# Row sums in four column tiles and rest maxima in three equal pieces of keys, in pooled attention with a channel mix

**Profile.** How to read it: one execution, slowest core, us unless ns; L and a number is a source line. 1 busy time by engine, 2 the same in 40 slices (tenths; PEclk the granted TensorE clock), 3 DMA queues, 4 the chain that set the end, 5 groups by cost and what they waited for, 6 DMA issues and landing times.

```text
span 785.4 us, 17104 instructions
## 1 busy us (share of the span) xinstructions
PE 775.5 (99%) x6333; PEld 647.5 (82%) x6333; DVE 637.3 (81%) x993; ACT 448.3 (57%) x1050; POOL 449.4 (57%) x357
## 2 busy tenths in 40 slices
PE   7999999999999999999999999999999999999998
PEld 5777777787778777777878999899989898999897
DVE  6887888888988889888787888988778888776655
ACT  4676668677778666787944455543355544333431
POOL 3799999999999999998794113311212431131100
PEclk9999999999999999999999999999999999999999
DMA  8676766686666776534412544123355121512212
GB/s 185 144 174 139 155 138 148 151 181 150 136 136 143 159 180 137 122 84 126 112 54 68 134 119 124 55 84 128 87 151 156 55 67 54 175 55 68 62 32 81
DMA packets 119122, 92.47 MB, mean 118 GB/s; under 512 B 78400, under 2 KB 100736, under 8 KB 115456
## 3 DMA queue, kind: packets, MB, share of 16 engines
q1 hardware_dynamic: 118880, 91.32, 47.2%
q10 hardware_dynamic: 160, 0.07, 0.0%
HBM read 78.09 MB, written 13.27 MB: 116 GB/s over the span
## 4 chain that ended last, share of the span: by engine, by line
PE 94%; DVE 4%; issue 1%; ACT 1%; DMA 1%; ACTq 0%; DVEq 0%
PE banks L1453 25%; PE banks L1442 21%; PE banks L839 17%; PE banks L828 15%; PE banks L772 5%; PE banks L826 4%; PE banks L1420 2%; PE banks L855 2%; DVE pm L1175 2%; PE banks L780 1%; DVE acc_end L1121 1%; DMA q_in_rows<-in_q_dram 1%; PE banks L790 0%; PE banks L805 0%; DVE kT L1150 0%
## 5 line engine op out<-in xcount | busy, mean ns | idle before, releaser
L670 POOL TENSOR_TENSOR acc<-acc,pT 128x576 f32<-128x576 f32 x160 | 235.1, 1470 | 23.5 <-POOL acc L670 0.4
L1031 ACT ACTIVATE pT<-banks 128x576 f32<-128x576 f32 x288 | 171.9, 660 | 75.9 <-PE banks L826 70.8
L1453 PE MATMUL banks<-w2f,hT 128*128 128x512 f32 x858 | 213.2, 393 | 0.0
L1453 PEld LDWEIGHTS banks<-w2f,hT 128*128 128x128 f32 x858 | 159.8, 188 | 29.2
L1175 DVE TENSOR_REDUCE pm<-banks 128x2 f32<-128x1024 f32 x128 | 153.5, 1222 | 37.0 <-PE banks L772 35.0
L828 PE MATMUL banks<-qT,kT 64*128 64x288 f32 x1728 | 163.0, 299 | 2.4 <-DVE pm L1175 1.1
L1531 ACT ACTIVATE hT<-mid 128x384 fp32r<-128x384 f32 x88 | 46.1, 524 | 180.5 <-DVE mid L1598 179.9
L828 PEld LDWEIGHTS banks<-qT,kT 64*128 64x128 f32 x1728 | 133.5, 184 | 17.9 <-DVE pm L1175 6.7
L839 PE MATMUL banks<-pT,vn 128*64 128x288 f32 x1152 | 145.9, 407 | 0.0
L447 POOL TENSOR_TENSOR w_sums<-w_stage 128x256 f32<-128x256 f32 x22 | 17.4, 793 | 222.4 <-DMA w_stage<-in_moe_w_ch_dram 222.4
L1598 DVE TENSOR_TENSOR mid<-banks,mid 128x384 f32<-128x384 f32 x154 | 85.5, 555 | 56.8 <-PE banks L1442 51.5
(11 more groups left out here) (133 smaller groups left out, 931.4 us busy)
## 6 DMA issues: line engine op xcount, KB each, us to landing
q_in_rows<-in_q_dram SPq DMA_DIRECT2D x56, 284.0 KB, 4.9
k_in_rows<-in_k_dram SPq DMA_DIRECT2D x56, 284.0 KB, 5.3
w_stage<-in_moe_w_ch_dram SPq DMA_DIRECT2D x24, 512.0 KB, 4.3
w_stage<-in_moe_w_ch_dram SPq DMA_DIRECT2D x48, 256.0 KB, 2.7
vn<-in_v_dram SPq DMA_DIRECT2D x16, 576.0 KB, 4.3
tokens<-xn SPq DMA_DIRECT2D x18, 256.0 KB, 2.6
token_sums<-tokens SPq DMA_DIRECT2D x72, 64.0 KB, 2.6
out_dram<-x SPq DMA_DIRECT2D x15, 256.0 KB, 3.5
```

What stands on the lines that cost most here:

```text
L670: nc.gpsimd.tensor_tensor(total, pT[:, h % 2, 0] if kt == 1 else total, pT[:, h % 2, kt], ALU.add).then_inc(chained, 1)
L1031: nc.scalar.activation(pT[:, h % 2, kt], pair_banks("S", n)[:, :, 0:HW], ACT.Exp, scale=SCALE).then_inc(exp_done, 1)
L1453: last = nc.tensor.matmul(banks[:, k % 2 * (CT // 2) + kk], hT[:, k, a, tokens], w2f[:, (2 * u + k // 2) % 4, b], start=p == 0 and k < 2 a ...
```

**Starting point.**

| | before |
|---|---|
| time, median of 3 | 787.1 us (787.05 to 787.2) |
| span of the profiled execution | 785.4 us |
| TensorE busy | 775.5 us (99%) |
| VectorE busy | 637.3 us (81%) |
| GpSimd busy | 449.4 us (57%) |
| ScalarE busy | 448.3 us (57%) |
| chain of waits, by engine | PE 94%, DVE 4% |
| row-sum products, line 855, in that chain | 2% |
| stretch 130 to 250 us | PE busy 119.89 of 120.00 us, DVE 102.82, POOL 112.39, ACT 88.05 |
| stretch 250 to 389 us | PE busy 137.38 of 139.00 us, DVE 119.52, POOL 124.91, ACT 107.70 |

**Reference program.**

```python
q_pool = q.reshape(B, H, S // 2, 2, D).mean(axis=3)          # 4, 8, 576, 64
scores = scale * np.matmul(q_pool, k.transpose(0, 1, 3, 2))  # 576 queries x 1152 keys
scores = scores - np.max(scores, axis=-1, keepdims=True)
attn = np.exp(scores)
attn = attn / (np.sum(attn, axis=-1, keepdims=True) + 1e-09)
out = np.matmul(attn, v)
```

**Modification.** The ones that "Z" multiplies with get 32 columns instead of 64. Each head's two halves of 288 queries go to a column tile of their own, so "Z" writes four groups of 32 partitions, and its pieces are ordered so that four products of similar width follow each other. The two halves of a row sum are joined where the sums are taken: a reduce over two columns in place of an addition of 1e-9, which the copy of the sums now brings in as a bias. "Z" stands behind the second value product at a pair's end instead of ahead of it. The rest maxima are made from three pieces of 384 keys instead of 512, 512 and 128.

```diff
+    THIRD = SEQ // 3
     PAIR_STEPS = ("M@4 S@6 ... M@0 S@2 S@6 M@4 S@0 M@2 "
-                  "S@6 M@4 S@0 E@3 L@6 PV@2 KQ@4 KA@6 SH@3 Z@1 PV@0")
+                  "S@6 M@4 S@0 E@3 L@6 PV@2 KQ@4 KA@6 SH@3 PV@0 Z@1")
...
-            tile_ones = sb("tile_ones", [128, QT, DH], f32, at)
+            tile_ones = sb("tile_ones", [128, QT, BLOCK], f32, at)
...
-                last = nc.tensor.matmul(pair_banks("L", j)[:, g], q_rest[:, j % 2],
-                                        kT[:, j % 2, 0, g * GW:(g + 1) * GW], start=True, stop=True)
+                last = nc.tensor.matmul(pair_banks("L", j)[:, g, 0:THIRD], q_rest[:, j % 2],
+                                        kT[:, j % 2, 0, g * THIRD:(g + 1) * THIRD], start=True, stop=True)
...
-                last = nc.tensor.matmul(dst[:, 128:128 + SEQ - KEYS_END], q_rest[:, n % 2],
-                                        kT[:, n % 2, 0, KEYS_END:SEQ], start=True, stop=True)
+                last = nc.tensor.matmul(dst[:, 128:128 + THIRD], q_rest[:, n % 2],
+                                        kT[:, n % 2, 0, GROUPS * THIRD:SEQ], start=True, stop=True)
...
-            for n, (t, at, col, width) in enumerate(cut):
+            by_half = [sorted((p for p in cut if p[1] // HW == c), key=lambda p: -p[3]) for c in range(2)]
+            for n in range(len(by_half[0])):
                 for s in range(2):
-                    last = nc.tensor.matmul(dst[s * DH:(s + 1) * DH, col:col + width], tile_ones[:, t],
-                                            acc[:, j % 2, at // HW, s, at % HW:at % HW + width],
-                                            start=n == 0, stop=n == len(cut) - 1)
+                    for c in range(2):
+                        t, at, col, width = by_half[c][n]
+                        rows = slice((2 * s + c) * BLOCK, (2 * s + c + 1) * BLOCK)
+                        last = nc.tensor.matmul(dst[rows, col:col + width], tile_ones[:, t],
+                                                acc[:, j % 2, c, s, at % HW:at % HW + width],
+                                                start=n == 0, stop=n == len(by_half[c]) - 1)
...
-            nc.scalar.copy(zs[:], pair_banks("Z", j)[:, 0, 0:128]).then_inc(z_copied, 1)
+            nc.scalar.activation(zs[:], pair_banks("Z", j)[:, 0, 0:128], ACT.Identity,
+                                 bias=tiny[:]).then_inc(z_copied, 1)
...
-                turned_sums = dst[:, 0:128].rearrange("p (s r) -> p r s", s=2)
-                last = nc.vector.tensor_scalar_add(sums_e[:], turned_sums[:, 0:QT], 1e-9)
+                turned_sums = dst[:, 0:128].rearrange("p (s c r) -> p r s c", s=2, c=2)
+                last = nc.vector.tensor_reduce(sums_e[:], turned_sums[:, 0:QT], AX.X, ALU.add)
...
+            for at in range(0, 128, BLOCK):
+                nc.vector.memset(tiny[at:at + BLOCK], 1e-9 if at // BLOCK % 2 == 0 else 0.0)
```

More of the change, by code:

```diff
@@ L186, in pooled_attention_channel_mix @@
         one = sb("one", [128, 1])
+        tiny = sb("tiny", [128, 1])
         pm = sb("pm", [128, FULL, 2, GROUPS + 1])
@@ L925, in take_end @@
                 last = nc.vector.tensor_reduce(pm_rest[:, GROUPS:GROUPS + 1],
-                                               dst[:, 128:128 + SEQ - KEYS_END].unsqueeze(1), AX.X, ALU.max)
+                                               dst[:, 128:128 + THIRD].unsqueeze(1), AX.X, ALU.max)
             if n >= 3:
                 wait(nc.vector, sums_inv, n - 3)
-                turned_sums = dst[:, 0:128].rearrange("p (s r) -> p r s", s=2)
-                last = nc.vector.tensor_scalar_add(sums_e[:], turned_sums[:, 0:QT], 1e-9)
+                turned_sums = dst[:, 0:128].rearrange("p (s c r) -> p r s c", s=2, c=2)
+                last = nc.vector.tensor_reduce(sums_e[:], turned_sums[:, 0:QT], AX.X, ALU.add)
             last.then_inc(end_taken, 1)
@@ L1187, in take_rest @@
                 dve.wait_ge(rest_scored, j + 1)
-                nc.vector.tensor_reduce(pm_rest[:, 0:GROUPS], pair_banks("L", j), AX.X, ALU.max).then_inc(rest_taken, 1)
+                nc.vector.tensor_reduce(pm_rest[:, 0:GROUPS], pair_banks("L", j)[:, :, 0:THIRD], AX.X, ALU.max).then_inc(rest_taken, 1)
             def join_maxima(j):
```

**Estimate beforehand.** TensorE was taken to bound the attention stage; about 12 of 16 pairs would keep 1.8 us in all, the others 1.3, sum 3.1, less 0.3 for longer small operations: 784.3 us, between 780.5 and 787.4.

**Effect.** Run time went down by 0.84%.

The changed kernel took 780.96 us (780.74 to 781.57, 4 runs), beside 787.15 us (787.05 to 787.79, 4 runs) for the kernel before on the same chip: ratio 0.9916, interval 0.9902 to 0.993. That is 6.2 us less. The profiled execution spans 779.8 us, 5.6 less than before.

A forecast was written before the change was run, and what follows sets the result against it.

The forecast's parts named there:

- the tie: Pair's end, second maxima product: VectorE's and TensorE's chains end within 0.08 us, so nearly all of 0.5 us becomes a wait.
- The row sums: Twelve row-sum products at a pair's end: four column tiles take about 0.55 us instead of 1.05, 0.5 us less a pair.
- the way to slower: Row sums: four narrow tiles hardly overlap, 1.3 us instead of 1.05; kernel at 790 us; chance of slower 0.07.
- The small operations: Longer small operations in the attention's pairs: 0.3 us taken off the summed gain of 3.1 us.
- The order: Pair's end, row sums behind the second value product: the swapped products wait for nothing new; no gain given.
- The maxima: Rest maxima in three products of 384 keys each: 0.46 and 0.23 us instead of 0.61 and 0.15, 0.07 us less a pair.

**Why the prediction missed most of the gain.**

The forecast was 784.3 us, 2.8 us less than before, with a range from 780.5 to 787.4. 780.96 us were measured, 6.2 us less: the way that was forecast, and 0.5 us inside the lower end of the range. That it lies inside is no proof of the mechanism, since 2.6 us of the gain came from something the prediction did not name. Without them the gain is 3.6 us, and its nearness to 2.8 is in part luck: ordinary pairs kept 0.48 us each, where most were given 0.15, and three other pairs lost about 1.5 us, where a gain was given.

**The main cause.** Two causes carry the gain of 6.2 us. The first is the work taken from TensorE, which an ordinary pair keeps whole: its period fell from 23.75 to 23.27 us, and with every tensor at its old address the changed kernel took 783.55 us, 3.6 below 787.15. The second is placement: the new bias column shifts the tensors behind it, and an unused column alone brought the kernel before to 784.15 us from 787.08, all of it in the channel mix.

**The step that failed: the tie.** The attention goes through 16 pairs of heads. Each pair ends with TensorE's two products of values, the row sums and the first products of maxima for the next pair; VectorE meanwhile turns the value products, adds exponentials and takes the first maximum. The prediction said that VectorE's chain and TensorE's end within 0.08 us of each other at the second maxima product, so that nearly all of the gain becomes a wait in about 12 of 16 pairs. It did not, in any ordinary pair: the two maxima products start 1.91 or 1.92 us apart before and after, and the period kept 0.48 us. The tie was read from one pair, and that pair had nearly the longest first addition: over pairs 2 to 8 of the kernel before this addition took 0.82, 1.80, 1.28, 0.76, 1.75, 1.37 and 1.02 us at the same period of 23.75. The pair read was the one with 1.75. Where it is short, VectorE stands idle afterwards until TensorE is done. In the pair just before the one read, by the timeline of VectorE in the kernel before:

```profile
158.54 0.76 DVE L1121 TENSOR_TENSOR acc_end<-pT 128x576 f32<-128x576 f32 x1
...
161.22 1.52 DVE L1121 TENSOR_TENSOR acc_end<-pT 128x576 f32<-128x576 f32 x1
163.77 0.48 DVE L1182 STREAM_TRANSPOSE oT<-banks 128x288 f32<-128x288 f32 x1 [1.03 <-PE banks L839]
```

The addition took 0.76 us, and VectorE then waited 1.03 us for TensorE's value product: twice the 0.48 us that the change takes away. The last links before the tie hang on TensorE itself. In the pair read, the turn of the second value product (187.52) could start only when TensorE ended that product at about 187.4, and the reduce behind it reads the first maxima product, which started at 187.33. Over pairs 2 to 8 that reduce ended 0.08 us ahead of the second maxima product every time, in the kernel before and in the changed one, whatever the addition took (0.76 to 1.80 us). So the 0.08 us is a distance between two of TensorE's own products with a reduce in between, and it moves along when TensorE gets faster; the row of the second product had no idle time in brackets. One point was not put to the test: in these pairs of the changed kernel the first addition took 1.19 to 1.43 us, so none met the shorter period with one of 1.8 us.

**The pairs with statistics.** In three pairs VectorE also takes statistics for the mix's normalization. The prediction did not set them apart and gave every pair a gain. In these three VectorE does set the period: with six statistics cut to 32 of 512 columns they took 70.07 us instead of 74.06. There the 1.44 us that TensorE saved (three times 0.48) gave nothing, and the additions took 1.73 us more than before. Together the change lost 1.61 us in them. Over the seven kernels with whole statistics, the three pairs took between 72.45 and 74.79 us and their six additions between 7.27 and 9.60 us, and the difference of the two stayed between 64.94 and 65.22: what these pairs gain or lose follows the length of the additions.

**The row sums.** They were expected to shrink from 1.05 us to 0.55 with full overlap of four column tiles; 0.63 us were measured, a saving of 0.42 us instead of 0.5. The overlap is real, and the way to slower, 1.3 us for them, did not come.

**The small operations.** The prediction took 0.3 us off for longer small operations. ScalarE's copy of the sums took 0.37 us instead of 0.27 and VectorE's step on them 0.17 instead of 0.16, and the ordinary pair shows no cost of it: it kept 0.48 us of about 0.49 saved on TensorE.

**The order.** The change also puts the row sums behind the second value product. The prediction said that the swapped products wait for nothing new, and that held; it gave the swap no gain. Alone it has none (787.04 against 787.16 us), but it spares a change of tile width: with the four tiles at the old place an ordinary pair took 23.47 us, and with the swap and the new pieces of the maxima 23.27, of which the maxima are 0.06. That leaves 0.14 us for the swap.

**The maxima.** Three equal pieces of keys were expected to save 0.07 us a pair and saved 0.06. Alone they leave the kernel at 787.55 us beside 787.08, unchanged within its interval: the pairs with statistics took the gain back (0.59 us more, with additions 0.78 us longer).

**The mix.** The mix is the two-layer stage behind the attention, and its second layer's products are the down products. The prediction had no term for it. From the first down product to the last it took 368.31 us before and 365.70 after; with the unused column alone 365.28, and with the changed work at old addresses 368.30. The rival explanation, that the mix gained because it starts earlier and in another phase to VectorE and the transfers, falls with that last number, for that kernel's mix began 3.6 us earlier than before and was as long. Which tensor's address matters, and why, stays open: all that are allocated behind the column move together, and other shifts were not tried.

**Why the additions vary.** This is read from the traces and was not tested by a run of its own. GpSimd adds exponentials in operations that start every 1.55 us or so and take about 1.41 us when undisturbed. In both kernels each addition of VectorE's that began while one of these ran took the rest of it plus 0.61 or 0.62 us, but for one with 0.69: with 1.19 us to go it took 1.80, with 0.75 us 1.37, with 0.14 us 0.76. The GpSimd operation that started while the addition ran mostly took 1.74 to 1.94 us. The Trainium skill, page "SBUF — State Buffer", section "Terms", says that VectorE and GpSimd hold their common port pair exclusively for a whole instruction; these durations agree. How long an addition takes thus depends on its phase to GpSimd. The phase differs between the kernels; that the shorter period is what changed it is an inference.

**What to carry to other kernels.**

A tie between two engines is not read from one round: look at the same place in several, and at whether the later engine shows idle time at all, for a chain may be long only because it waits for the one that you mean to shorten. A step that starts at a fixed distance behind the other engine's own work moves along with it. Group products by tile width, and put an odd one where the tiling changes anyway. When a change adds or resizes an on-chip tensor, time it once with the addresses of the other tensors kept, and once with the shift alone; here the shift was worth nearly as much as the work.

**What the runs showed of the hardware.**

- An unused column of four bytes per partition, which moves the tensors allocated behind it, shortened the mix's stretch of 368.3 us by 3.0 us. The addresses were not read, so how far the tensors moved is not known. The median distance of 512-column products was 231 ns in the five kernels without the column at that place and 227 ns in the three with it.
- Four 32-column tiles stream side by side: the 24 records of the row sums took 0.63 us, where two 64-column tiles took 1.05 us.
- A change of tile width from 64 to 32 columns cost 0.10 us going in and about 0.05 us coming out.
- In pairs 2 to 12, VectorE's addition of two tensors (128 x 576) took 0.72 to 1.80 us by its phase to GpSimd's, in the kernel before and the changed one.
